# Copying the turned probabilities out of PSUM in two halves in some attention steps

**Profiler page.** The page is one execution under the profiler, slowest core; times in us unless marked ns, Lnnn a source line. Parts: engine busy times, 40 slices in busy tenths (PEclk is TensorE's granted clock), DMA queues, the critical chain, the costliest instruction groups (busy, mean ns, idle before and its releaser), DMA issues.

```text
span 911.3 us, 13559 instructions
## 1 busy us (share of the span) xinstructions
PE 879.4 (96%) x4970; PEld 764.4 (84%) x4970; DVE 374.9 (41%) x724; ACT 414.4 (45%) x698; POOL 364.1 (40%) x284
## 2 busy tenths in 40 slices
PE   7899999999987899999999999999999999999997
PEld 5676666666656799999999999998889899899896
DVE  6777676777647412212222222213333333233222
ACT  5777777777753133434344444413452232232222
POOL 6352433124600266775565655589652101000000
PEclk9999999999999799999999999999999999999999
DMA  7754474445320145765656535354522100000000
GB/s 165 181 132 114 114 179 107 119 112 122 116 97 20 38 130 169 228 200 173 217 172 223 168 116 181 121 183 129 168 90 70 58 23 23 35 0 0 35 1 36
DMA packets 67830, 103.98 MB, mean 114 GB/s; under 512 B 32788, under 2 KB 34836, under 8 KB 67764
## 3 DMA queue, kind: packets, MB, share of 16 engines
q1 hardware_dynamic: 52672, 72.75, 28.2%
q0 software_dynamic: 5488, 15.51, 5.5%
q10 hardware_dynamic: 9604, 14.88, 5.0%
HBM read 64.61 MB, written 20.81 MB: 94 GB/s over the span
## 4 chain that ended last, share of the span: by engine, by line
PE 90%; DVE 3%; ACT 3%; issue 2%; DMA 1%; POOL 1%; SPq 0%; ACTq 0%; POOLq 0%; DVEq 0%
PE psS L986 16%; PE psS L1138 15%; PE psS L1153 10%; PE psS L1004 8%; PE psV L860 7%; PE psT L846 7%; PE psS L833 7%; PE psV L1153 5%; PE psV L1004 4%; PE psM L1004 4%; ACT probT L1576 2%; PE psT L1019 1%; PE psM L793 1%; PE psT L965 1%; PE psM L787 1%
## 5 line engine op out<-in xcount | busy, mean ns | idle before, releaser
L576 POOL TENSOR_TENSOR W<-staged,W 128x1024 fp32r<-128x1024 f32 x80 | 191.7, 2397 | 127.5 <-ACT W L1643 108.9
L986 PE MATMUL psS<-xT_hi,W 128*128 128x416 f32 x512 | 142.3, 359 | 1.1 <-DVE xT_lo L1425 1.1
L1138 PE MATMUL psS<-x2T_hi,W 128*128 (+1 forms) x512 | 132.4, 340 | 0.0
L1225 DVE TENSOR_REDUCE psS<-psS 128x1 f32<-128x768 f32 x96 | 92.6, 964 | 39.9 <-PE psS L833 37.4
L1576 ACT ACTIVATE probT<-psT 128x768 f32<-128x768 f32 x96 | 78.0, 812 | 53.8 <-PE psT L846 53.0
L1431 DVE SCALAR_TENSOR_TENSOR hT_lo<-psS,hT_hi 128x416 fp32r<-128x416 f32 x64 | 37.9, 592 | 155.8 <-ACT hT_hi L1636 155.8
L1567 ACT ACTIVATE prob<-psS,exp_arg 128x768 f32<-128x768 f32 x96 | 95.6, 996 | 11.7 <-DVE exp_arg L1230 11.6
L1138 PEld LDWEIGHTS psS<-x2T_hi,W 128*128 128x128 f32 x512 | 93.0, 188 | 5.2 <-POOL W L576 0.4
L833 PE MATMUL psS<-W 128*128 128x384 f32 x384 | 92.1, 362 | 2.9 <-ACT prob L1567 1.7
L986 PEld LDWEIGHTS psS<-xT_hi,W 128*128 128x128 f32 x512 | 92.8, 188 | 2.4 <-issue 1.2
L1520 DVE TENSOR_TENSOR g_sb<-psS,sig 128x384 f32<-128x384 f32 x64 | 35.7, 558 | 138.6 <-ACT sig L1745 138.6
(11 more groups left out here) (264 smaller groups left out, 1396.2 us busy)
## 6 DMA issues: line engine op xcount, KB each, us to landing
staged<-in_moe_w SPq DMA_DIRECT2D x64, 512.0 KB, 3.6
ys_dram<-x_sb ACTq DMA_DIRECT2D x68, 208.0 KB
W<-q_parts SPq DMA_DIRECT2D x15, 384.0 KB, 4.8
W<-k_hi SPq DMA_DIRECT2D x15, 384.0 KB, 5.4
staged<-in_moe_w_in SPq DMA_DIRECT2D x8, 512.0 KB, 3.9
staged<-in_moe_w_out SPq DMA_DIRECT2D x8, 512.0 KB, 3.6
v_raw<-in_v SPq DMA_DIRECT2D x8, 384.0 KB, 3.2
x_dram<-x_sb SPq DMA_DIRECT2D x2, 1536.0 KB, 7.0
```

The costliest lines, as they stand in the source:

```text
L576: nc.gpsimd.tensor_tensor(W[:, at + BLOCK:at + BLOCK + CH], staged[:, n % 2], W[:, at:at + CH].bitcast(F32), ALU.subtract).then_inc(s_spli ...
L986: mm = nc.tensor.matmul(psS[:, 0, f % 2, 0:TM], W[:, at:at + P], x[:, t % 2, c], start=c == 0 and n == 0, stop=c == DC - 1 and n == 2)
L1138: mm = nc.tensor.matmul(psS[:, 0, f % 2, 0:GN], W[:, at:at + P], x[:, bass.ds(buf + c * GN, GN)], start=c == 0 and n == 0, stop=c == DC - ...
L1225: nc.vector.tensor_reduce(neg_max(o)[:, 0:1], psS[:, o, :, 0:HALF], mybir.AxisListType.XY, ALU.max, negate=True).then_inc(s_stat, 1)
```

**Old kernel.**

| what | value |
|---|---|
| time, median of 3 runs | 912.75 us (911.65 to 913.68) |
| the profiled execution's own time | 913.11 us |
| its span | 911.3 us |
| PE (TensorE matmul) busy | 879.4 us, 96% |
| DVE (VectorE) busy | 374.9 us, 41% |
| ACT (ScalarE) busy | 414.4 us, 45% |
| POOL (GpSimd) busy | 364.1 us, 40% |
| attention, 100 to 140 us: PE, DVE, ACT busy | 39.04, 27.93, 29.51 us of 40 |
| granted TensorE clock, 0 to 260 us | 1.00 of full speed |

**Reference program.**

```python
def attention(q, k, v, proj):                      # q, k, v: (2, 8, 768, 64), 16 heads in all
    q_bucket = bucket(q @ proj > 0)                # six signs make a bucket
    k_bucket = bucket(k @ proj > 0)
    mask = q_bucket[..., :, None] == k_bucket[..., None, :]
    scores = where(mask, q @ k.T / sqrt(64), -1e9)
    attn = softmax(scores, axis=-1)
    return attn @ v
x = attention(q, k, v, proj)   # seen as (1536, 512)
x = two_of_eight_experts(x)    # router, top 2 of 8, relu(x @ w1) @ w2, weighted
h = x @ w_in
out = (h * sigmoid(1.702 * h)) @ w_out
```

**Patch.** In a bare step the six transposes signal after the third and after the sixth, ScalarE copies `psT` with two instructions of 128x384, each of which waits for its three transposes, and the transposes of the step behind it wait for each half's copy before they overwrite that half. All other steps keep one copy. The counts of the two semaphores are worked out by `turned_out`.

```diff
--- before.py
+++ after.py
@@ -421,14 +421,24 @@
 
             return n // PS + 1, UNIT_STEPS.get(n % PS, -1)
 
+        def bare(n):
+
+            pr, u = unit_at(n)
+            hd, t = divmod(n, NT)
+            return n + 2 < STEPS and not (pr < PAIRS and u >= 0) and (hd == 0 or t in (2, 4))
+
+        def turned_out(n, half):
+
+            return sum(2 if bare(m) else 1 for m in range(n)) + (half + 1 if bare(n) else 1)
+
         def attention_over(eng):
 
             eng.wait_ge(s_unit, units_done(PAIRS, 0))
             eng.wait_ge(s_hi, 4 * PAIRS)
             eng.wait_ge(s_ud, drained(PAIRS, 0))
             eng.wait_ge(s_qklo, 4 * (PAIRS - 1))
-            eng.wait_ge(s_T, STEPS)
-            eng.wait_ge(s_evA, STEPS)
+            eng.wait_ge(s_T, turned_out(STEPS - 1, 1))
+            eng.wait_ge(s_evA, turned_out(STEPS - 1, 1))
             eng.wait_ge(s_exp, STEPS)
             eng.wait_ge(s_bias, STEPS)
             eng.wait_ge(s_back, HEADS)
@@ -837,19 +847,21 @@
 
             def transposes(n):
                 pe.wait_ge(s_exp, n + 1)
-                at_least(pe, s_evA, n)
                 if n == 0:
                     pe.wait_ge(s_ud, 6)
                 for half in range(2):
+                    if n and (half == 0 or bare(n - 1)):
+                        pe.wait_ge(s_evA, turned_out(n - 1, half))
                     for j in range(NT // 2):
                         c = half * (NT // 2) + j
                         last = nc.tensor.transpose(psT[:, half, j * P:(j + 1) * P], prob[:, n % 2, c * P:(c + 1) * P], ident[:])
-                last.then_inc(s_T, 1)
+                    if half or bare(n):
+                        last.then_inc(s_T, 1)
 
             def weighted(hd, part):
 
                 if part == 0:
-                    pe.wait_ge(s_evA, NT * (hd + 1))
+                    pe.wait_ge(s_evA, turned_out(NT * (hd + 1) - 1, 1))
                     pe.wait_ge(s_v[hd // 2 % 2], 16 * (hd // 4 + 1))
                     if hd < HEADS - 1:
                         at_least(pe, s_norm, hd)
@@ -1563,18 +1575,25 @@
             def exponentials(n):
                 o = n % 2
                 act.wait_ge(s_bias, n + 1)
-                at_least(act, s_T, n - 1)
+                if n >= 2:
+                    act.wait_ge(s_T, turned_out(n - 2, 1))
                 nc.scalar.activation(prob[:, o, :].rearrange("p (a c) -> p a c", a=2), psS[:, o, :, 0:HALF], ACT.Exp,
                                      bias=exp_arg[:, o, 0:1], scale=exp_arg[:, o, 1:2],
                                      accum_out=row_sum[:, (n // NT) % 2, n % NT:n % NT + 1]).then_inc(s_exp, 1)
 
             def evac(n):
                 hd, t = divmod(n, NT)
-                act.wait_ge(s_T, n + 1)
                 if t == 0:
                     at_least(act, s_AV, CHUNKS * (hd - 1))
-                nc.scalar.activation(probT[:, hd % 2, :, t * P:(t + 1) * P].rearrange("p (a c) q -> p a c q", a=2),
-                                     psT[:, :, 0:HALF].rearrange("p a (c q) -> p a c q", q=P), ACT.Copy).then_inc(s_evA, 1)
+                if bare(n):
+                    for half in range(2):
+                        act.wait_ge(s_T, turned_out(n, half))
+                        nc.scalar.activation(probT[:, hd % 2, half * (NT // 2):(half + 1) * (NT // 2), t * P:(t + 1) * P],
+                                             psT[:, half, 0:HALF].rearrange("p (c q) -> p c q", q=P), ACT.Copy).then_inc(s_evA, 1)
+                else:
+                    act.wait_ge(s_T, turned_out(n, 1))
+                    nc.scalar.activation(probT[:, hd % 2, :, t * P:(t + 1) * P].rearrange("p (a c) q -> p a c q", a=2),
+                                         psT[:, :, 0:HALF].rearrange("p a (c q) -> p a c q", q=P), ACT.Copy).then_inc(s_evA, 1)
 
             act.dma_start(q_raw[:, :, 1], q_v[1].rearrange("p (t d) -> p t d", d=D)).then_inc(s_q, 16)
             act.dma_start(proj_sb[D:P, :], proj).then_inc(s_proj, 16)
```

**Outcome.** Faster: a run takes 0.75% less time than it did.

The changed kernel takes 905.92 us (median of 6 runs, 905.41 to 906.06), against 912.21 us for the kernel before (median of 6 runs, the three known before and three beside the changed kernel). The ratio is 0.9925, with a 95% interval from 0.9916 to 0.9935: faster, by about 6.3 us. The profiled execution took 906.06 us with a span of 904.3 us, 7.0 less than the span before.

What follows compares the result with a forecast made beforehand. TensorE was taken to bound attention, busy 39.04 of 40 us. A gain of 0.45 us for each of about 16 steps, 7 us, less a little for second bare steps and extra waits, gave 906.3 us, range 903.8 to 910.0.

Steps and rivals of the forecast that it cites:

- A blocked step costs 0.45 us, not the 0.29 of idle time shown: Behind a bare attention step, scores to next transposes take 1.23 us instead of 0.78, as matmuls no longer overlap.
- The first half is ready at about 130.0 and the copies end near 131.0: In a bare step, three transposes done near 130.0, half copies ending near 130.5 and 131.0, next transposes from about 130.82.
- Two copies cost 0.18 us more than one: The extra 0.18 us of copying falls on ScalarE, which has room because its next exponential waits for VectorE anyway.
- Something off for the second bare step of a pair, and for extra waits between the halves: In attention, a little taken off the 7 us gain: the exponential comes closer, and TensorE waits between halves.
- The gain is 0.45 us for each of about 16 steps, 7 us in all: Attention's bare steps: 0.45 us gained in each of about 16, 7 us before a little is taken off.
- 6.45 us less than the 912.75 us of before: Whole kernel: 7 us gain with a little taken off, giving the predicted 906.3 us.
- The later stages simply start earlier: After attention: the later stages are bound by TensorE and should simply start earlier.
- The other side: Attention: extra waits break transposes and weight loads, longer copies delay exponentials; 0.15 us in 18 steps, about 915.5 us; slower 0.06.

**Why the prediction was right.**

The forecast was 906.3 us, from 903.8 to 910.0, with 85% for faster; 905.92 us came. The main cause of the gain is that TensorE no longer waits for the copy of the turned probabilities behind the 18 bare steps (those of `bare` in the diff, where nothing but the next scores stands between one step's transposes and the next's). The distance from the scores to the next transposes falls there from 1.23 to 0.78 us, the value without a wait, and attention's 96 steps take 6.75 us less in the trace. It takes both overlaps: with the copies still split but without either overlap the kernel took 913.42 us, with the early start alone 908.43 us, with the release by halves alone 907.06 us, with both 905.92 us. The kernel before took 912.52 us beside the first three and 912.21 us beside the last.

| copy and release | distance behind a bare step | time |
|---|---|---|
| one copy (before) | 1.23 us | 912.52 us |
| two copies, no overlap | 1.29 us | 913.42 us |
| early start only | 0.97 us | 908.43 us |
| release by halves only | 0.92 us | 907.06 us |
| both (changed kernel) | 0.78 us | 905.92 us |

Point by point:

- *A blocked step costs 0.45 us, not the 0.29 of idle time shown.* Right, and the step that carried the sum. The row of idle time counts only the gap after the modelled end of the last matmul; two groups of matmuls that follow each other without a wait overlap. In the kernel before, scores that end at 130.98 are followed by blocked transposes at 131.27, a gap of 0.29, but unblocked transposes start 0.16 before the scores end. The gaps alone would have given 16 x 0.29 = 4.6 us, and attention gained 6.75.
- *The first half is ready at about 130.0 and the copies end near 131.0 (with transposes from 129.46 on).* The first half was right: ScalarE began to copy it 0.53 us after the start of the transposes. The copies ended 1.40 us after that start, where the forecast had 1.54, since it took 0.18 us as the price of two copies.
- *Two copies cost 0.18 us more than one.* Too large. The halves take 0.489 us each (0.496 had been assumed), but the pair takes 0.87 us, not 0.98, since the second begins 0.11 us before the first ends. Against 0.81 for one copy that is 0.06, and the kernel with two copies and no overlap lost just that: 1.14 us over 18 steps. The sum of the forecast did not hold this price, so the error did no harm.
- *Something off for the second bare step of a pair, and for extra waits between the halves.* The first is right: after step 46 the scores start 0.66 us behind the transposes (132.03 to 132.69) and not 0.57 (127.69 to 128.26), because they need the PSUM buffer of an exponential that ended at 132.55, which itself had waited 0.50 us for VectorE. Where TensorE runs earlier, the exponentials come nearer to its path: ScalarE's waits for VectorE's bias grew from 6.5 to 9.5 us between 40 and 300 us. The scores came late in this way behind the second bare step of four pairs (0.09 to 0.10 us each) and behind step 88 (0.29). The extra wait between the halves costs nothing visible: six transposes take 0.82 us with it and without.
- *The gain is 0.45 us for each of about 16 steps, 7 us in all.* Right in size: there are 18 bare steps, 16 of them after 40 us, and these 16 gave the gain. The two before 40 us gave nothing that lasted: the first three bare steps gained 0.43 us together, which is what the third of them gained.
- *6.45 us less than the 912.75 us of before.* 6.3 us came (medians), and here some luck came in. 16 x 0.45 us is 7.2, so the forecast had taken some 0.75 off by judgement. The trace shows 0.45 of that (7.2 against 6.75). The other 0.39 us in the profiled executions is a late start of attention, which the forecast did not have and which does not come from the copies (last section).

The waits of TensorE from 10 to 60 us say where the early gain went. First the kernel before, then the changed one:

```profile
PE psM L787 <- DVE W L1198: 0.9, 1, 0.9
...
PE psS L833 <- DMA W<-k_lo: 0.6, 1, 0.6
```

```profile
PE psM L797 <- DVE W L1210: 1.3, 1, 1.3
...
PE psS L843 <- DMA W<-k_lo: 1.1, 1, 1.1
```

The 0.38 us gained behind step 3 turned into a longer wait of a unit's transposes for VectorE to read their bank (0.9 to 1.3 us), and the 0.44 us gained behind step 8 into a longer wait for the transfer of the next pair's k (0.6 to 1.1 us): its landing, not TensorE, sets when step 10 begins there. The kernels with less overlap agree: with the early start alone, the release alone and no overlap the two waits were 1.1, 1.2 and 0.8 us, and 0.9, 0.9 and 0.6 us. The earlier TensorE comes, the longer it waits there. In the later pairs the changed kernel does not wait for the transfer; the two kernels with one overlap each waited 0.3 us more for it once, in the last pair that prepares another.

- *The later stages simply start earlier.* Right in the main. The stretch from the last transposes of attention to the first matmul of the experts took 53.31 us before and 52.44 after in the profiled executions, and 52.56, 53.36 and 52.78 in the three experiments. The diff does not touch that part, and its length does not follow the copies (the second and the fourth of these five are the changed kernel and the release alone, both with gains in attention). It goes with the granted clock. A run of 24 small matmuls in that stretch took 2.88 us in the three kernels with the shorter stretches, where the clock was 1.00 of full speed (2.4 GHz), and 3.38 and 3.34 us in the kernel before and with the release alone, where it was 0.81 and 0.83, part of the time at the level of 1.2 GHz. Why it fell earlier there isn't shown. So of the 7.0 us that the profiled span fell by, 6.36 us stood at the last transposes of attention and 0.87 came from this stretch, while the rest of the program took 0.2 us longer (599.97 and 600.15 us). The 0.87 us covers the 0.7 us by which the span fell more than the medians did (6.3 us).
- *The other side: broken runs of transposes and late exponentials, 915.5 us.* The runs of transposes were not broken. Exponentials did set TensorE's start in a few places, but by 0.1 to 0.3 us each and in five of the 18 steps. Even without any overlap two copies cost 0.06 us a step and not the 0.15 feared.

On the price of a split the Trainium skill, "ScalarE: Activation LUTs", section "What ACT_TABLE_LOAD costs", states 186 ns + 0.833 ns for each element of a row for an instruction whose scale and bias are immediates, and that ScalarE instructions in a row overlap by about 93 ns. By it 384 elements take 0.506 us and 768 take 0.826 (an estimate from the page's figures). The trace agrees within 0.02 us: 0.489 us for 384 elements, 0.811 for 768, and 0.11 of overlap. The rows of the changed kernel (min/median/max in ns):

```profile
L1595 ACT ACTIVATE probT<-psT x78: 797/811/826, 17.8 to 252.6; 128x768 f32<-128x768 f32 x78
L1591 ACT ACTIVATE probT<-psT x36: 480/489/493, 24.2 to 247.2; 128x384 f32<-128x384 f32 x36
```

On the two banks the Trainium skill, "PSUM — Partial Sum Buffer", section "Summary: rules for kernel authors", tells you to read one bank while a matmul writes another. The trace agrees that this runs without slowing either side: the transposes stay at 0.82 us while ScalarE reads the other bank, and the pair of copies at 0.87 us whether or not the next transposes write the other bank meanwhile.

**What to carry to other kernels.**

Where one buffer of several banks stands between a producer, a copy and the next producer, split the signal and the release by bank: here each of the two overlaps took 0.26 to 0.31 us off a blocked step and both together 0.45, for 0.06 us of extra copying. Price a wait on TensorE by the distance between starts with and without it, not by the idle time shown (0.45 against 0.29 here). And count only the steps where the copy ends last, and look for what stands just behind it. Here a transfer took back the 0.44 us gained behind step 8.

**What the runs showed that was not expected.**

Behind step 88, the second of the bare steps in the last pair, only 0.14 us was gained. The timeline of the changed kernel there:

```profile
233.15 1.90 POOL L581 TENSOR_TENSOR W<-staged,ones_col 128x1024 fp32r<-128x1024 f32 x1
...
233.66 1.41 DVE L1247 TENSOR_SCALAR row_den<-row_sum 128x6 f32<-128x6 f32 x1
...
235.21 0.92 DVE L1237 TENSOR_REDUCE psS<-psS 128x1 f32<-128x768 f32 x1
...
236.17 0.22 DVE L1242 SCALAR_TENSOR_TENSOR exp_arg<-no_match,psS 128x2 f32<-128x2 f32 x1
236.43 0.99 ACT L1580 ACTIVATE prob<-psS,exp_arg 128x768 f32<-128x768 f32 x1 [0.86 <-DVE exp_arg L1242]
...
236.70 0.82 PE L857 MATMUL psT<-ident,prob 128*128 128x128 f32 x6
...
237.56 0.97 PE L843 MATMUL psS<-W 128*128 128x384 f32 x4
...
238.37 0.82 PE L857 MATMUL psT<-ident,prob 128*128 128x128 f32 x6
```

VectorE's TENSOR_SCALAR on 128x6, 0.165 us as a rule, took 1.41 us and ended as GpSimd's instruction beside it did (235.07 and 235.05). All that follows on VectorE came late, the exponential at 236.43 waited 0.86 us for it, and the scores that need its buffer came at 237.56, 0.86 us behind the transposes instead of 0.57. In the kernel before, the same instruction met GpSimd at 238.94 and took 0.54 us, and again both ended together (239.48 and 239.45). With the early start alone, the release alone and no overlap it took 0.75, 0.79 and 0.39 us, and each time it ended 0.03 us behind GpSimd's. In each of the five traces VectorE's instruction had started after GpSimd's; another of its kind, which started 0.12 us before one of GpSimd's, took its 0.165 us. So where the two meet moves with the timing, and in the changed kernel the meeting was the costliest. The Trainium skill, "SBUF — State Buffer", section "Who interferes with whom", states that VectorE and GpSimd share a pair of ports which one of them holds exclusively; the common ends in these traces agree with that, and no run here tests it alone.

The profiles of the changed kernel and of the three experiments all start attention's steps late, by about 0.4 us, against the one profile of the kernel before. The difference arises before the first scores. First the kernel before, then the changed one:

```profile
5.07 1.06 PE L812 MATMUL psS<-ident,q_raw 128*128 128x128 f32 x6
...
6.90 4.37 POOL L582 TENSOR_SCALAR W<-q_parts 64x768 fp32r<-64x768 f32 x2 [3.16 <-ACT q_parts L1560]
...
11.59 1.66 PE L833 MATMUL psS<-W 128*128 128x384 f32 x8 [0.40 <-DVE W L1219]
```

```profile
5.08 1.49 PE L822 MATMUL psS<-ident,q_raw 128*128 128x128 f32 x6
...
7.28 4.37 POOL L592 TENSOR_SCALAR W<-q_parts 64x768 fp32r<-64x768 f32 x2 [3.54 <-ACT q_parts L1572]
...
11.97 1.66 PE L843 MATMUL psS<-W 128*128 128x384 f32 x8 [0.40 <-DVE W L1231]
```

The six matmuls that turn the first q take 1.06 us in the kernel before and 1.49 in each of the other four. There the last of them start 0.21 us apart and before 0.11, though the view gives a granted clock of 1.00 for both. GpSimd's instructions and the first scores follow 0.38 us later. The diff does not touch these matmuls; whether other executions of the kernel before begin so too isn't on record. The 0.4 us is not part of the gain counted from step 0, and it is 0.04% of the time.
